# Two engines emptying the two banks of a round at once, in a mixed recurrent, mixing and attention kernel

### What is the reference?

```python
# stage 1: B, H, S, D = 4, 8, 768, 40
for t in range(S):
    y[:, :, t] = einsum('bhd,bhde->bhe', rt, state)
    Sa = einsum('bhde,bhe->bhd', state, at)
    state = state * wt[:, :, None, :] - einsum('bhd,bhe->bhde', Sa, bt)
    state = state + einsum('bhd,bhe->bhde', vt, kt)
# stage 2: x is (4, 768, 320)
u = x + ((x.transpose(0, 2, 1) @ U) @ V).transpose(0, 2, 1)
x = u + maximum(u @ w_ch1, 0.0) @ w_ch2
# stage 3: for each expert e of 4, with gate weights of the top two
scores = where(causal, -1e9, scale * (q @ k.T)); a = softmax(scores)
out += gate_e * (a @ v @ wo[e])
```

### What was edited?

In the groups `A1`, `A2`, `B1` and `C1`, VectorE works on bank 0 and ScalarE on bank 1 as soon as the group is full, and then each takes the other bank, when the other engine has done its part there. An operation that covered both banks becomes two, one for each. In round 6 all products now land in bank 0 of the slot. ScalarE's two copies of 64 partitions that brought half of `M5` to the other half of the partitions are gone; instead the left operand of these products, half of `QO`, is brought over by two DMAs per chunk into the new tile `QX`.

```diff
-            def put_back(i, ps):
-                freed(nc.scalar.copy(M5[:, 0:C], ps[:, 0, 2 * TM:2 * TM + C]), "B1", i)
-                for p in range(2):
-                    freed(nc.scalar.copy(M5[half(1 - p), C:2 * C], ps[half(p), 1, 2 * TM:2 * TM + C]), "B1", i)
+            def other_bank(y, group, i):          # ScalarE
+                if y == 1:
+                    is_full(act, group, i)
+                else:
+                    partly_out(act, first_bank(group, i), group, i)
+                return PB[PLACE[group, i][0]][:, y, :]
...
                 elif what == "B1":                # ScalarE
-                    ps = after_vector("B1", n, "r2", "r5")
-                    if "r2" in members_of("B1", n):
-                        sums(TM_[2], "B1", n, ps)
-                    if "r5" in members_of("B1", n):
-                        put_back(n, ps)
+                    for y in (1, 0):
+                        b_ = other_bank(y, "B1", n)
+                        if "r2" in members_of("B1", n):
+                            freed(nc.scalar.copy(TM_[2][:, y * 2 * TM:(y + 1) * 2 * TM], b_[:, 0:2 * TM]), "B1", n)
+                        if "r5" in members_of("B1", n):
+                            freed(nc.scalar.copy(M5[:, y * C:(y + 1) * C], b_[:, 2 * TM:2 * TM + C]), "B1", n)
...
+            def own_bank(y, group, i):            # VectorE
+                if y == 0:
+                    is_full(dve, group, i)
+                else:
+                    partly_out(dve, first_bank(group, i), group, i)
+                return PB[PLACE[group, i][0]][:, y, :]
...
                 elif what == "B1":                # VectorE
-                    is_full(dve, "B1", n)
-                    ps = PB[PLACE["B1", n][0]]
-                    if chunk_of("r2", n) is not None:
-                        flipped(2, "B1", n, ps)
-                    if chunk_of("r5", n) is not None:
-                        freed(nc.vector.transpose(by_bank(N5[:]), ps[:, :, 2 * TM:2 * TM + C]), "B1", n)
+                    for y in range(2):
+                        b_ = own_bank(y, "B1", n)
+                        if chunk_of("r2", n) is not None:
+                            flipped(2, y, "B1", n, b_)
+                        if chunk_of("r5", n) is not None:
+                            freed(nc.vector.transpose(N5[:, y * C:(y + 1) * C], b_[:, 2 * TM:2 * TM + C]), "B1", n)
...
+            # SyncE, at C2, once the products of chunk n are out
+                        taken(sp, "s3", n)
+                        for p in range(2):
+                            sp.dma_start(gt(at(QX, n)[half(1 - p), :])[:, :, 0:HC],
+                                         ug(at(QO, n))[half(p), 1, :, 0:HC]).then_inc(qx_in[n % 2], 16)
...
             def round6(n, out):                   # TensorE
                 taken(pe, "r5", n)
-                return rounds(out, 2 * TM, HC, by_head(at(QO, n), C), by_head(M5, HC))
+                pe.wait_ge(qx_in[n % 2], 32 * (n // 2) + 32)
+                for g, p, u in HEADS:
+                    x = 2 * u + g
+                    left = (at(QX, n) if u else at(QO, n))[half(p), g * C:(g + 1) * C]
+                    mm = nc.tensor.matmul(out[half(p), 0, 2 * TM + x * HC:2 * TM + (x + 1) * HC], left,
+                                          M5[half(p), x * HC:(x + 1) * HC], start=True, stop=True)
```

More of the change, by code:

```diff
@@ L102, in drains_of @@
         i, = args
-        ops = {"r1": 3, "r2": 2, "r3": 2, "r4": 2, "r5": 4, "r6": 1, "r7": 1, "U": 1, "o2": 1, "X": 1, "o3": 1, "s2": 1,
+        ops = {"r1": 6, "r2": 4, "r3": 4, "r4": 4, "r5": 4, "r6": 1, "r7": 2, "U": 1, "o2": 1, "X": 1, "o3": 1, "s2": 1,
                "s1": 3, "s3": 3, "ST": 1, "o1": 2}
@@ L297, in program @@
         BKf = sb("BKf", [P, 8 * C])
+        QX = ring("QX", 2, 2 * C)
         Q0, QO, UP = sb("Q0", [P, 4 * C]), ring("QO", 2, 4 * C), sb("UP", [P, 8 * TM])
@@ L346, in program @@
         ea_in, la_in = [sem(f"ea_in{j}") for j in range(EA_DEPTH)], [sem(f"la_in{j}") for j in range(2)]
+        qx_in = [sem(f"qx_in{j}") for j in range(2)]
         vt_in = [sem(f"vt_in{j}") for j in range(VT_DEPTH)]
@@ L380, in partly_out, with first_bank @@
             eng.wait_ge(drained[slot], target - drains_of(*step) + ops)
+        def first_bank(group, i):
+            ops = {"r1": 3, "r2": 2, "r3": 2, "r4": 2, "r5": 2, "r6": 1, "r7": 1}
+            return sum(ops[x] for x in members_of(group, i))
         def freed(op, *step):
@@ L398, in pair, with gt2 @@
             return ps[:, :, lo:lo + 2 * w].rearrange("p u (g t) -> p u g t", g=2)
+        def gt2(ap, w):
+            return ap.rearrange("p (x t) -> p x t", t=w)
         def gt(ap):
@@ L495, in _ @@
                     sp.dma_start(WO[:], t["wo"].rearrange("(j p) n -> p j n", p=P)).then_inc(rest_in, 16)
-                elif what in ("C2", "C4") and "ST" in members_of(what, i):
+                elif what in ("C2", "C4"):
+                    n = chunk_of("s3", i)
+                    if "s3" in members_of(what, i):
+                        taken(sp, "s3", n)
+                        for p in range(2):
+                            sp.dma_start(gt(at(QX, n)[half(1 - p), :])[:, :, 0:HC],
+                                         ug(at(QO, n))[half(p), 1, :, 0:HC]).then_inc(qx_in[n % 2], 16)
                     n = chunk_of("ST", i)
-                    if n + VT_DEPTH < N:
+                    if "ST" in members_of(what, i) and n + VT_DEPTH < N:
                         taken(sp, "ST", n)
@@ L539, in _ @@
                                   top_ones.unsqueeze(1).unsqueeze(1).to_broadcast([P, 2, 2, HC])).then_inc(preset, 1)
-            for tile in QO:
-                nc.gpsimd.memset(ug(tile)[:, :, :, HC:C], 0.0).then_inc(preset, 1)
+            for tile in (*QO, *QX):
+                nc.gpsimd.memset(gt(tile[:])[:, :, HC:C], 0.0).then_inc(preset, 1)
             def make_qi(j, n):
@@ L599, in _ @@
             act.wait_ge(padded, 3 + BK_DEPTH)
[L601 to L608, removed]
-            def put_back(i, ps):
-                freed(nc.scalar.copy(M5[:, 0:C], ps[:, 0, 2 * TM:2 * TM + C]), "B1", i)
-                for p in range(2):
-                    freed(nc.scalar.copy(M5[half(1 - p), C:2 * C], ps[half(p), 1, 2 * TM:2 * TM + C]), "B1", i)
+            def other_bank(y, group, i):
[4 more added lines that the diff above has]
+                return PB[PLACE[group, i][0]][:, y, :]
             def keys(n, i, ps):
@@ L628, in _ @@
                 if what == "A1":
[L629 to L637, removed]
+                    for y in (1, 0):
+                        b_ = other_bank(y, "A1", n)
+                        if "r4" in members_of("A1", n):
+                            freed(nc.scalar.copy(gt2(M4[:, y * C:(y + 1) * C], HC), gt2(b_[:, 0:2 * TM], TM)[:, :, C:TM]),
+                                  "A1", n)
+                        if "r7" in members_of("A1", n):
+                            freed(nc.scalar.copy(MF[:, y * 2 * C:(y + 1) * 2 * C], b_[:, 2 * TM:2 * TM + 2 * C]), "A1", n)
@@ L638, in _ @@
                 elif what == "A2":
-                    ps = after_vector("A2", n, "r1")
-                    freed(nc.scalar.copy(by_bank(at(VK, chunk_of("r1", n))[:]), ps[:, :, 4 * C:4 * C + 2 * D]), "A2", n)
+                    for y in (1, 0):
+                        b_ = other_bank(y, "A2", n)
+                        freed(nc.scalar.copy(at(VK, chunk_of("r1", n))[:, y * 2 * D:(y + 1) * 2 * D],
+                                             b_[:, 4 * C:4 * C + 2 * D]), "A2", n)
                 elif what == "B1":
-                    ps = after_vector("B1", n, "r2", "r5")
@@ L647, in _ @@
                 elif what == "C1" and "r3" in members_of("C1", n):
-                    sums(TM_[3], "C1", n, after_vector("C1", n, "r3", "r6"))
+                    for y in (1, 0):
+                        b_ = other_bank(y, "C1", n)
+                        freed(nc.scalar.copy(TM_[3][:, y * 2 * TM:(y + 1) * 2 * TM], b_[:, 0:2 * TM]), "C1", n)
                 elif what == "B2" and "X" in members_of("B2", n):
@@ L726, in _, with flipped @@
             dve.wait_ge(consts_in, 16)
-            def flipped(j, group, i, ps):
-                freed(nc.vector.transpose(ug(QT[j]), pair(ps, 0, TM)[:, :, :, 0:C]), group, i)
+            def own_bank(y, group, i):
[4 more added lines that the diff above has]
+                return PB[PLACE[group, i][0]][:, y, :]
+            def flipped(j, y, group, i, b_):
+                freed(nc.vector.transpose(gt(QT[j][:, y * 2 * C:(y + 1) * 2 * C]), gt2(b_[:, 0:2 * TM], TM)[:, :, 0:C]),
+                      group, i)
             def scan(n):
@@ L841, in _ @@
                 elif what == "A1" and chunk_of("r4", n) is not None:
-                    is_full(dve, "A1", n)
-                    flipped(4, "A1", n, PB[PLACE["A1", n][0]])
+                    for y in range(2):
+                        flipped(4, y, "A1", n, own_bank(y, "A1", n))
                 elif what == "A2":
```

(34 more changed lines are left out.)

### Where does the old version spend its time?

One profiled execution on the slowest core, in us unless ns is written; L12 is line 12 of the kernel. 1 busy time (PEld: TensorE's weight loads), 2 busy tenths in 40 slices (PEclk: granted clock), 3 DMA queues, 4 the chain that ended last, 5 costly groups with the idle time before them and its releaser, 6 DMA issues. The chain is left out here.

```text
span 1128.5 us, 43282 instructions
## 1 busy us (share of the span) xinstructions
PE 993.0 (88%) x19008; PEld 722.2 (64%) x19008; DVE 580.4 (51%) x1405; ACT 383.6 (34%) x1210; POOL 261.0 (23%) x448
## 2 busy tenths in 40 slices
PE   3777777799999888799999898799999798999987
PEld 2666677556666677666666677666666676655556
DVE  5555555344435588724435777724435675210275
ACT  2233332222222345532222445523212455310155
POOL 3434333222222332212222332212212320000000
PEclk9877755699999889999999889999999999999989
DMA  7122322213412132202112131201211111000000
GB/s 238 60 87 84 85 85 73 85 36 90 124 49 64 59 90 70 64 28 65 59 47 65 59 91 60 71 31 45 61 46 40 49 40 49 27 1 0 1 13 25
DMA packets 48107, 68.14 MB, mean 60 GB/s; under 512 B 19760, under 2 KB 34992, under 8 KB 47920
## 3 DMA queue, kind: packets, MB, share of 16 engines
q1 hardware_dynamic: 47920, 65.36, 19.7%
HBM read 57.47 MB, written 7.86 MB: 58 GB/s over the span
## 5 line engine op out<-in xcount | busy, mean ns | idle before, releaser
L545 POOL TENSOR_TENSOR QI<-QT,masks 128x256 f32<-128x256 f32 x144 | 105.5, 733 | 454.7 <-ACT M L613 179.3
L729 DVE STREAM_TRANSPOSE QT<-PB 128x256 f32<-128x256 f32 x192 | 83.9, 439 | 117.6 <-PE PB L1000 104.1
L1000 PE MATMUL PB<-TM,QI 64*64 64x96 f32 x2304 | 92.1, 282 | 34.2 <-POOL QI L545 27.6
L1211 PE MATMUL PB<-uf,W 128*128 128x384 f32 x320 | 113.0, 499 | 1.2 <-issue 1.2
L1243 PE MATMUL PB<-work,W 128*128 128x384 f32 x320 | 109.5, 493 | 0.0
L608 ACT COPY TM<-PB 128x384 f32<-128x384 f32 x96 | 46.1, 480 | 184.9 <-DVE N L857 99.2
L1000 PEld LDWEIGHTS PB<-TM,QI 64*64 64x64 f32 x2304 | 63.9, 152 | 64.7 <-issue 48.5
L1211 PEld LDWEIGHTS PB<-uf,W 128*128 128x128 f32 x320 | 58.3, 191 | 47.4 <-issue 13.5
L1243 PEld LDWEIGHTS PB<-work,W 128*128 128x128 f32 x320 | 58.9, 190 | 37.4
L561 POOL TENSOR_TENSOR BK<-EA,INV 128x160 f32<-128x160 f32 x96 | 49.5, 536 | 131.1 <-DVE INV L746 131.1
L929 DVE TENSOR_SCALAR work<-PB 128x384 f32<-128x384 f32 x40 | 22.3, 558 | 107.2 <-PE PB L1218 53.9
(11 more groups left out here) (146 smaller groups left out, 1999.3 us busy)
## 6 DMA issues: line engine op xcount, KB each, us to landing
EA<-ea_dram SPq DMA_DIRECT2D x48, 498.0 KB, 3.5
LA<-la_dram SPq DMA_DIRECT2D x48, 384.0 KB, 3.4
VT<-vt_dram SPq DMA_DIRECT2D x48, 80.0 KB, 2.9
x_mid_dram<-XO SPq DMA_DIRECT2D x192, 20.0 KB, 1.9
xs<-x_mid_dram SPq DMA_DIRECT2D x24, 160.0 KB, 2.9
out_dram<-work SPq DMA_DIRECT2D x24, 160.0 KB, 2.1
W<-w_dram SPq DMA_DIRECT2D x7, 320.0 KB, 4.2
W<-w_dram SPq DMA_DIRECT2D x1, 1280.0 KB, 10.4
```

Source lines behind the costliest of these rows:

```text
L545: nc.gpsimd.tensor_tensor(gt(QI[j][:]), gt(QT[j][:]), (eye if j == 1 else twice).unsqueeze(1).to_broadcast([P, 4, C]), ALU.add).then_inc(q ...
L729: freed(nc.vector.transpose(ug(QT[j]), pair(ps, 0, TM)[:, :, :, 0:C]), group, i)
L1000: mm = nc.tensor.matmul(out[half(p ^ u), u, col:col + w], left(g, p, u), right(g, p, u), start=True, stop=True)
L1211: mm = nc.tensor.matmul(b_[:, j, 0:HW], W1[:, f, lo:lo + P], uf[:, f, j * HW:(j + 1) * HW], start=(f == 0 and m % 2 == 0), stop=(f == 1 an ...
```

### How long did it take before?

| | |
|---|---|
| time, median of 3 runs | 1127.04 us (1122.87 to 1133.88) |
| the profiled execution: time / span | 1130.33 us / 1128.5 us |
| TensorE busy | 993.0 us (88%) |
| VectorE busy | 580.4 us (51%), 1405 instructions |
| ScalarE busy | 383.6 us (34%), 1210 instructions |
| GpSimd busy | 261.0 us (23%), 448 instructions |
| mean granted TensorE clock | 0.914 of full speed |

### Faster or slower?

The edit saved 0.63% of the run time.

| | before | after |
|---|---|---|
| median | 1127.5 us (13 runs) | 1120.81 us (13 runs) |
| ratio, 95% interval | | 0.9937 [0.9911, 0.9963] |
| profiled execution: time / span | 1130.33 / 1128.5 us | 1120.37 / 1118.5 us |
| VectorE busy, instructions | 580.4 us, 1405 | 621.7 us, 1693 |
| ScalarE busy, instructions | 383.6 us, 1210 | 397.6 us, 1402 |

The kernel became 0.63% faster, 7.1 us by the ratio. The two profiled executions lie 10 us apart, because the one of before is some 3 us over its median; the medians and the ratio decide.

The account below looks back on a forecast made before the run. TensorE was taken as the bound in most of the span, waiting also for the chain of drains where the first recurrence runs alone. 7 us (XS), 3 (QI) and 1 (clock) gave 11 gained: 1116 us, between 1096 and 1134.

Parts of the forecast that it names:

- The chain from the start on B1 to TensorE: In B1, from VectorE's start to TensorE: 2.26 us falling to 1.65, as ScalarE starts at once.
- the 0.45 us of the estimate: In B1's chain, the time for XS and the hand to TensorE, about 0.45 us.
- TensorE's wait behind XS: First batch entry's recurrence alone: 24.5 us of waits in 12 periods, each 0.6 us shorter, 7 us gained.
- the one behind QI: TensorE's wait, 16.4 us in 15 times: 0.2 us less each, 3 us, as VectorE's A2 work gets longer.
- The sum: Shorter waits for XS and QI, 7 and 3 us, added to 10 us of kernel time.
- The DMAs stay off the path: The transfers of QO's half have over a period of time, so no cost was counted.
- no effect there: After the first batch entry's recurrence alone, TensorE is nearly full, so nothing was counted.
- The strongest way to the slow side: Beside attention VectorE waits for ScalarE: some 60 groups lose 0.4 us each, 24 us, ending at 1140 us.
- The microsecond for the clock: In the first stage, shorter idle stretches may lift the granted clock a little, another 1 us.

### Why was the prediction right in size, and where its reasons were not?

The prediction was 1116 us, 11 us less than before, in a range from 1096 to 1134; measured were 1120.81 us, 0.63% less, 7.1 us. The main cause of the outcome is the exchange of banks, which shortens the chains from a full slot to the next operand, less what the other half of the change costs: with the exchange alone, and no transfers, the kernel took 0.9867 of the time before, about 15 us less, and the whole change 0.9937, about 7 us less. The transfers' half gives half of the gain back. That the forecast came out near was in part luck, since it left out effects on both sides.

- The chain from the start on B1 to TensorE was to fall from 2.26 to 1.65 us; one that the trace shows took 1.25. The hand to TensorE was the 0.45 us of the estimate (152.38 to 152.83); the two banks took 0.80 us (151.58 to 152.38), not 1.2, because the second copy of a bank starts 0.21 us after the first, which takes 0.32. TensorE's wait behind XS fell by 12.1 us where 7 were forecast, the one behind QI by 6.0 where 3 were. So the waits fell by 1.7 and 2 times the estimate. For XS the mechanism is shown: the chain took 1.73 us in one `B1` of the kernel with the transfers alone (156.49 to 158.22) and 1.59 in one with the exchange alone (153.37 to 154.96), so each half has a part in it; the transfers alone brought its wait to 18.1 us, the exchange alone to 17.5, and the exchange in B1 with the transfers to 12.2. For QI it is not shown which group's exchange counts: with it in B1 alone the wait was 14.1 us, in the three others alone 13.8, in all four 10.4.
- The sum took waits for time. They fell by 18 us together, but the first stage became only 9.3 us shorter in one trace and 7.6 in another. Of the rest 6.9 us turned up in one place: TensorE now waits 9.8 us for WS, 2.9 before, and 7.8 in a second trace of the same kernel. A likely reason, not shown, is that TensorE comes to it sooner and VectorE, with 11 us more work in the stage, does not; with the same work of VectorE but round 6 in another order the wait was 5.3 us. The forecast had left out that a shorter wait at one point can make another one bind.
- "The DMAs stay off the path" was right for the transfers themselves: made but not read, beside the old round 6, they left the time at 0.9894, near the 0.9867 without them. The step that failed is that nothing was counted for what they were made for. They let round 6 write straight, rows of one half to partitions of the same half and all into one bank. Its 16 matmul instructions, equal in number and size, then take 0.38 us to the next group in place of 0.20 at the full clock, and 0.67 in place of 0.39 at half. Where TensorE is full that is on the path: six chunks beside the mixing took 127.58 us in place of 126.03, 0.26 us for each, in every kernel with round 6 in that form, and 126.02 in both without it. That is also what the trace shows around round 6 itself: from its first product to the mixing's next matmul are 1.62 us in place of 1.36. Over the 36 chunks after the first stage it is 9.4 us if all of it counts; the exchange without the transfers and with the old round 6 made them 7 to 8 us shorter than the whole change.
- Nothing was counted either for the exchange after the first stage, in the rest of the recurrence from the twelfth of ScalarE's 48 copies into XS to the last. With the exchange and no transfers that rest took 743.0 us, and 737.1 with the transfers made but unread, where it took 749.6 before: 6.6 us or more gained, by single traces. In the six chunks beside the mixing alone the exchange gave nothing (126.02 against 126.03). Most of the gain lies where attention runs beside the recurrence: from the 19th of these copies to the 26th, the 32nd to the 38th and the 43rd to the last it is 4.1 of the 6.6 us, and 9.4 of the 12.5. In the whole change these three stretches became 3.2 us shorter and the others of the rest 3.8 us longer (a second trace: 3.0 and 4.1), 750.2 against 749.6 us in all, and so "no effect there" looked right in total. The two halves do not simply add: with the new round 6 but no exchange in the rest, that rest took 749.5 and 752.2 us, not the 759 that 9.4 us more would make, and what the exchange adds to it there is within the spread of single traces.
- The strongest way to the slow side, VectorE standing still beside attention until ScalarE has done its bank, did not show. VectorE's work after the first stage grew from 408.3 to 436.5 us, and the kernel with the exchange in the first stage alone was not faster than the whole change (1123.84 against 1120.62 us).
- The microsecond for the clock can't be told, and the clock may have moved more than that. The mean granted clock of the first stage was 0.66 before, 0.73 and 0.70 in two executions of the changed kernel; one of its chunks that ran wholly at the full level, 2.4 GHz, took 11.4 us, and ones at half, 1.2 GHz, 14.4. In the trace with the stage 9.3 us shorter TensorE was also 5.2 us less busy there than before, in the other, 7.6 us shorter, 1.9 us more. How these levels fall differs from run to run, and the reading is not firm: the first chunk reads 1.00 in both traces of the changed kernel, with TensorE busy 7.7 us in one and 11.2 in the other.

The Trainium skill, TensorEngine Tiling (Array Packing), section Tile-to-Partition Mapping, lists for 64x64 tiles four tiles, each a pair of a half of the input partitions and a half of the output partitions, and its Key Properties (section Tiling Modes) say that different tiles can load and multiply in parallel. By that rule the old round 6 used all four tiles and the new one two, and the trace agrees: 0.20 us became 0.38. It agrees too that alternating between the two tiles did not bring it back (0.34 us). The same page of the Trainium skill, section Gotcha 1: PSUM Pressure, says that different row tiles write to different PSUM banks. In the new round 6 both halves of the rows wrote bank 0, on different partitions; in the old one too each of the two banks got products from both halves, at 0.20 us. So that the halves share a bank is not enough to make it slow, but whether all 16 in one bank are slow, or the two unused tiles cost the time, no run here separates.

### What carries over to other kernels?

When two engines empty a two-bank tile, let each start on its own bank and swap: by that alone the chain fell from 2.26 to 1.59 us, and with the small copies gone too to 1.25, for 41 us more VectorE work, none of which showed as lost time where TensorE was full; where it was not, a wait for VectorE's next result grew from 2.9 to 9.8 us. But treat each half of a change by itself. To save 0.44 us of copies on ScalarE, this one rearranged small matmuls so that they use two of the four pairs of row and column halves and one bank, and on the busiest engine that cost 0.26 us for each chunk where this engine is full. Before small matmuls are rearranged, list for each the half it reads, the half and the bank it writes, and measure the step over the group in a stretch where TensorE is full.

### What did the runs show of the hardware that was not expected?

- 16 matmul instructions of 64 rows, 64 columns and 32 streamed columns took 0.20 us to the next group (full clock) on four pairs of halves and two banks, 0.38 on two pairs of halves and one bank, 0.34 on the same with the two alternating. The mean of one matmul hardly moves (227 ns before, 230 to 233 after, 233 to 240 alternating); only the distance between starts shows it.
- By the start times of the trace, matmuls on different halves do not always start in the order of the program: after the change two of the next group start at 519.80, the last of round 6 at 519.86.
- Halving an operation saves little of it: VectorE's transposition of 128x256 took 439 ns, of 128x128 309 ns; ScalarE's copy of 128x384 480 ns, of 128x192 320 ns. The exchange pays where the chain counts, not in busy time.
- With TensorE full, the time of six chunks repeated within 0.02 us over kernels whose medians differ by about 1% (126.03 and 126.02 us at a ratio of 0.9867). A step of 0.26 us per chunk was plain there and lost in the whole time.
